# Windowed attention and two MLPs on one core: reciprocals of the sums before they are spread, copies shared by engine, first mixes on GpSimd

**Profile.** How to read it: one execution, slowest core, us unless ns; L and a number is a source line. 1 busy time by engine, 2 the same in 40 slices (tenths; PEclk the granted TensorE clock), 3 DMA queues, 4 the chain that set the end, 5 groups by cost and what they waited for, 6 DMA issues and landing times.

```text
span 584.2 us, 7597 instructions
## 1 busy us (share of the span) xinstructions
PE 540.1 (92%) x2760; PEld 435.6 (75%) x2760; DVE 256.8 (44%) x539; ACT 261.8 (45%) x506; POOL 210.6 (36%) x114
## 2 busy tenths in 40 slices
PE   4778776669999999999999999999999999999997
PEld 3656554557888878888888887888888888888886
DVE  6788876667618851331002796123234302322002
ACT  4555765554837763452221675545323222443210
POOL 2112211033443444343434433434434343434431
PEclk9899997789999999999999999999999999999999
DMA  5333472103233223233232432222332223432311
GB/s 162 101 112 108 116 240 71 50 1 112 75 105 103 77 78 104 72 108 97 83 108 86 166 109 73 90 91 76 104 107 74 100 81 110 144 108 77 104 37 72
DMA packets 55191, 56.85 MB, mean 97 GB/s; under 512 B 4464, under 2 KB 47472, under 8 KB 55152
## 3 DMA queue, kind: packets, MB, share of 16 engines
q1 hardware_dynamic: 51552, 53.19, 29.7%
q10 hardware_dynamic: 3600, 3.16, 1.6%
HBM read 53.19 MB, written 3.15 MB: 96 GB/s over the span
## 4 chain that ended last, share of the span: by engine, by line
PE 84%; DVE 6%; issue 4%; ACT 3%; DMA 1%; DVEq 0%; SPq 0%; ACTq 0%
PE bank L522 13%; PE bank L577 8%; PE bank L509 8%; PE bank L576 8%; PE bank L511 8%; PE bank L580 8%; PE bank L514 5%; PE bank L516 5%; PE bank L538 4%; PE bank L541 4%; PE bank L537 4%; PE bank L476 3%; PE bank L439 3%; PE bank L456 3%; DVE scale_x L794 2%
## 5 line engine op out<-in xcount | busy, mean ns | idle before, releaser
L406 POOL TENSOR_TENSOR wlo<-raw,whi 128x1024 fp32r<-128x1024 f32 x78 | 188.4, 2416 | 255.3 <-PE bank L522 146.0
L637 ACT ACTIVATE whi<-raw 128x1024 fp32r<-128x1024 f32 x78 | 82.3, 1056 | 90.3 <-PE bank L580 90.3
L836 DVE SCALAR_TENSOR_TENSOR up_lo<-bank,up_hi 128x512 fp32r<-128x512 f32 x48 | 33.2, 692 | 109.3 <-ACT up_hi L688 109.3
L509 PE MATMUL bank<-z_hi,whi 128*128 128x512 f32 x192 | 75.9, 395 | 0.0
L577 PE MATMUL bank<-whi,up_lo 128*128 128x512 f32 x192 | 75.7, 394 | 0.0
L576 PE MATMUL bank<-whi,up_hi 128*128 128x512 f32 x192 | 75.6, 394 | 0.0
L511 PE MATMUL bank<-z_lo,whi 128*128 128x512 f32 x192 | 75.6, 394 | 0.0
L580 PE MATMUL bank<-wlo,up_hi 128*128 128x512 f32 x192 | 75.5, 393 | 0.0
L624 ACT ACTIVATE probs<-probs,ntop 128x232 f32<-128x232 f32 x96 | 45.7, 476 | 52.0 <-DVE ntop L779 52.0
L688 ACT ACTIVATE up_hi<-bank 128x512 fp32r<-128x512 f32 x48 | 28.7, 597 | 75.1 <-PE bank L522 75.1
L423 POOL TENSOR_SCALAR den<-total 128x256 f32<-128x256 f32 x24 | 20.6, 858 | 105.5 <-ACT probs L624 90.1
(11 more groups left out here) (94 smaller groups left out, 833.7 us busy)
## 6 DMA issues: line engine op xcount, KB each, us to landing
raw<-in_moe_w_ch SPq DMA_DIRECT2D x48, 512.0 KB, 3.5
raw<-in_moe_w_k SPq DMA_DIRECT2D x12, 512.0 KB, 3.4
raw<-in_moe_w_v SPq DMA_DIRECT2D x12, 512.0 KB, 3.7
v_cell<-in_v_cells SPq DMA_DIRECT2D x24, 192.0 KB, 2.4
k_cell<-in_k_cells SPq DMA_DIRECT2D x24, 180.0 KB, 3.0
q_cell<-in_q_cells SPq DMA_DIRECT2D x24, 128.0 KB, 2.6
raw<-in_moe_w_r SPq DMA_DIRECT2D x6, 512.0 KB, 3.7
out<-x_tok ACTq DMA_DIRECT2D x12, 256.0 KB, 2.3
```

The source lines that it names most:

```text
L406: po.tensor_tensor(wlo[u % 2][:, :], raw[u % NW][:, :], whi[u % NW].bitcast(F32), ALU.subtract).then_inc(w_lo, 1)
L509: pe.matmul(o, hi[:, a], z_hi[:, c, :], start=c == 0, stop=False, skip_group_check=True)
L637: ac.activation(whi[u % NW], raw[u % NW][:, :], ACT.Copy).then_inc(w_hi, 1)
```

**Starting point.**

| what | value |
|---|---|
| time, median of 3 runs | 587.42 us |
| the profiled execution's own time, its span | 585.97 us, 584.2 us |
| TensorE busy over the span | 540.1 us (92%) |
| VectorE, ScalarE, GpSimd busy | 256.8, 261.8, 210.6 us |
| TensorE busy, 0 to 120 us (six stretches of 20 us) | 12.32, 14.82, 15.06, 15.42, 13.72, 13.80 us |
| granted clock in those stretches | 1.00, 0.83, 1.00, 1.00, 0.83, 0.74 |
| TensorE busy, 150 to 584 us | 429.98 of 434.00 us, clock 1.00 |

**Reference program.**

```python
def _attn_ref(q, k, v, n_global, n_local):         # (2, 8, 768, 64), 8 global keys, 96 local
    ...
    scores = np.where(keep, scores + bias, -1000000000.0)
    a = np.exp(scores - np.max(scores, axis=-1, keepdims=True))
    a = a / (np.sum(a, axis=-1, keepdims=True) + 1e-09)
    return np.matmul(a, v)
def _moe_ref(x, mu_k, mu_r, w_k, w_v, w_r):        # x (2, 768, 512), d_ff 1024
    xk, xr = mu_k * x + (1 - mu_k) * x_prev, mu_r * x + (1 - mu_r) * x_prev
    k = np.maximum(xk @ w_k, 0.0)
    return sigmoid(xr @ w_r) * (k * k @ w_v)
def _moe2_ref(x, g_ln, w_ch1, w_ch2):              # d_ff 2048
    return x + np.maximum(layer_norm(x) * g_ln @ w_ch1, 0.0) @ w_ch2
```

**Patch.** VectorE takes the reciprocals of the sums as a 128x4 tile, GpSimd spreads them to 128x256, TensorE transposes the spread reciprocals and ScalarE copies them from PSUM to `scale_x`. ScalarE now copies the transposed probabilities of half 0 of every cell and VectorE those of half 1 (before: VectorE only half 1 of every other cell). GpSimd makes the first four key mixes and their rests, at cells 11, 14, 17 and 20 (before: ScalarE and VectorE at 17, 18, 19, 20); ScalarE still rounds them. The first three weights are loaded behind cells 8, 11 and 14 (before: all behind cell 16) and rounded in steps 14, 17 and 20 (before 18, 20, 22). The queries and keys of a cell come in one transfer.

```diff
-        MIX_AT = (17, 18, 19, 20)
+        MIX_AT, WEIGHTS_AFTER, WEIGHTS_AT = (11, 14, 17, 20), (8, 11, 14), (14, 17, 20)
...
+            sp.dma_start(qk_cell[c % 4][:, :], qk_cells[c]).then_inc(d_qk[c % 4], 16)
...
+                if c in WEIGHTS_AFTER:
+                    load_unit(sp, WEIGHTS_AFTER.index(c))
...
+        def pool_den(po, c):
+            po.wait_ge(probs_done, 4 * c + 4)
...
+            po.tensor_scalar(den[:, c % 2, :], total[:, c % 2, :], 1e-9, None, ALU.add).then_inc(den_done, 1)
+        def pool_spread(po, c):
+            po.wait_ge(recip_done, c + 1)
...
+            po.tensor_copy(recip[c % 2][:, :, :], den[:, c % 2, :].unsqueeze(2).broadcast_to([P, 4, D])).then_inc(spread, 1)
+        def pool_mix(po, n):
...
+            po.tensor_scalar(f[:, :, :], xT[:, n, :, 0:HB], omk[:, n:n + 1], None, ALU.mult).then_inc(mix_a, 1)
...
+            po.tensor_scalar(now[:, :, :], xT[:, n, :, 1:HB + 1], muk[:, n:n + 1], None, ALU.mult).then_inc(mix_b, 1)
...
+            po.tensor_tensor(f[:, :, :], f[:, :, :], now[:, :, :], ALU.add).then_inc(mix_f, 1)
...
             for c in range(CELLS):
+                pool_den(po, c)
+                if c >= 1:
+                    pool_spread(po, c - 1)
+                if c - 1 in MIX_AT:
+                    pool_mix(po, MIX_AT.index(c - 1))
+                if c - 2 in MIX_AT:
+                    pool_mix_lo(po, MIX_AT.index(c - 2))
...
             for i in range(STEPS + 1):
+                if 0 <= i - 3 < CELLS:
+                    act_scale(ac, i - 3)
                 if i < CELLS:
                     act_exp(ac, i, 0)
                     act_exp(ac, i, 1)
...
+                if 0 <= i - 1 < CELLS:
+                    act_pT(ac, i - 1)
...
+                if i in WEIGHTS_AT:
+                    act_weights(ac, WEIGHTS_AT.index(i))
...
                 if i - 1 in MIX_AT:
                     act_mix_hi(ac, 0, MIX_AT.index(i - 1), 1)
...
         def dve_x(ve, c):
...
-            ve.reciprocal(scale_x[:, :], den_view(c)).then_inc(scale_done, 1)
...
-                if 0 <= i - 1 < CELLS and on_dve(i - 1, 1):
-                    dve_pT(ve, i - 1, 1)
+                if 0 <= i - 1 < CELLS:
+                    dve_recip(ve, i - 1)
+                    dve_pT(ve, i - 1)
...
-                if i in MIX_AT:
-                    dve_mix(ve, 0, MIX_AT.index(i), 1)
-                if i - 1 in MIX_AT:
-                    dve_mix_lo(ve, 0, MIX_AT.index(i - 1), 1)
```

More of the change, by code:

```diff
@@ L16, with windowed_attention_mlp @@
 NEG_DIST = 2.0 ** 60
-def windowed_attention_mlp(nc, q, k, v, q_cells, k_cells, v_cells, n_global, n_local, mu_k, mu_r, w_k, w_v, w_r, g_ln, w_ch1, w_ch2, out):
+def windowed_attention_mlp(nc, q, k, v, qk_cells, v_cells, n_global, n_local, mu_k, mu_r, w_k, w_v, w_r, g_ln, w_ch1, w_ch2, out):
     B, H, S, D = q.shape
@@ L67, in ab @@
             return att.enter_context(nc.sbuf_tensor(name, shape, dt))
-        q_cell = [ab(f"q_cell{i}", [P, HB]) for i in range(4)]
-        k_cell = [ab(f"k_cell{i}", [P, KW]) for i in range(4)]
+        qk_cell = [ab(f"qk_cell{i}", [P, HB + KW]) for i in range(4)]
         v_cell = [ab(f"v_cell{i}", [P, 3, 2, D]) for i in range(4)]
@@ L74, in windowed_attention_mlp @@
         ntop, total = ab("ntop", [P, 2, 4]), ab("total", [P, 2, 4])
-        den, scale_x = [ab(f"den{i}", [P, 4, D]) for i in range(2)], ab("scale_x", [P, HB])
+        den, recip, scale_x = ab("den", [P, 2, 4]), [ab(f"recip{i}", [P, 4, D]) for i in range(2)], ab("scale_x", [P, HB])
+        now = ab("now", [P, B, HB])
         rel = ab("rel", [P, W])
@@ L123, in windowed_attention_mlp @@
         s_full, pv_done = ([sem(f"{n}{u}") for u in range(2)] for n in ("s_full", "pv_done"))
-        top, probs_done, pT_full, pT_act, pT_dve, den_done, den_full, scale_done, xT_done = (
-            sem(n) for n in ("top", "probs_done", "pT_full", "pT_act", "pT_dve", "den_done", "den_full", "scale_done", "xT_done"))
+        top, probs_done, pT_full, pT_act, pT_dve, den_done, recip_done, spread, spread_full, scale_done, xT_done = (
+            sem(n) for n in ("top", "probs_done", "pT_full", "pT_act", "pT_dve", "den_done", "recip_done", "spread", "spread_full", "scale_done", "xT_done"))
         chain = sem("chain")
@@ L128, in windowed_attention_mlp @@
         w_hi, w_lo, unit = sem("w_hi"), sem("w_lo"), sem("unit")
-        mix_a, mix_f, x_hi, x_lo = (sem(n) for n in ("mix_a", "mix_f", "x_hi", "x_lo"))
+        mix_a, mix_b, mix_f, x_hi, x_lo = (sem(n) for n in ("mix_a", "mix_b", "mix_f", "x_hi", "x_lo"))
         g_full = sem("g_full")
@@ L163, in x_view, with spread_view @@
             return bank[:, O_BANK[c % 2], 0:HB]
-        def den_view(c):
+        def spread_view(c):
             return bank[:, O_BANK[c % 2], HB:2 * HB]
[L168 to L172, removed]
         TABLES = [("first", 0), ("odd", 0), ("first", 1), ("odd", 1), ("first", 2), ("odd", 2), ("first", 3), ("odd", 3),
@@ L201, in g_bank, with x_ready @@
             return bank[:, use % 4, :]
+        def x_ready(blk, c):
+            return blk * PAIRS + NP + c + 1
         GEN_START = 1 + 4 + 1 + NT + H + 2
@@ L370, in load_cell @@
                     sp.wait_ge(s_full[u], 2 * (c - 3))
-            sp.dma_start(q_cell[c % 4][:, :], q_cells[c]).then_inc(d_qk[c % 4], 16)
-            sp.dma_start(k_cell[c % 4][:, :], k_cells[c]).then_inc(d_qk[c % 4], 16)
+            sp.dma_start(qk_cell[c % 4][:, :], qk_cells[c]).then_inc(d_qk[c % 4], 16)
             if c >= 4:
@@ L393, in sync @@
                 load_cell(sp, c)
-                if c == 16:
-                    for u in range(NW):
-                        load_unit(sp, u)
+                if c in WEIGHTS_AFTER:
+                    load_unit(sp, WEIGHTS_AFTER.index(c))
             branch(sp, load_flag(sp), general_sync)
@@ L399, in sync, with pool_mix_lo @@
                 load_unit(sp, u)
+        def pool_den(po, c):
+            po.wait_ge(probs_done, 4 * c + 4)
+            if c >= 2:
+                po.wait_ge(spread, c - 1)
+            po.tensor_scalar(den[:, c % 2, :], total[:, c % 2, :], 1e-9, None, ALU.add).then_inc(den_done, 1)
+        def pool_spread(po, c):
+            po.wait_ge(recip_done, c + 1)
+            if c >= 2:
+                po.wait_ge(spread_full, c - 1)
+            po.tensor_copy(recip[c % 2][:, :, :], den[:, c % 2, :].unsqueeze(2).broadcast_to([P, 4, D])).then_inc(spread, 1)
+        def pool_mix(po, n):
+            f = x_f[n % 2]
+            po.wait_ge(om_done, 2)
+            po.wait_ge(xT_done, x_ready(0, n))
+            if n >= 2:
+                po.wait_ge(x_lo, n - 1)
+            po.tensor_scalar(f[:, :, :], xT[:, n, :, 0:HB], omk[:, n:n + 1], None, ALU.mult).then_inc(mix_a, 1)
+            if n:
+                po.wait_ge(mix_f, n)
+            po.tensor_scalar(now[:, :, :], xT[:, n, :, 1:HB + 1], muk[:, n:n + 1], None, ALU.mult).then_inc(mix_b, 1)
+            po.wait_ge(mix_a, n + 1)
+            po.wait_ge(mix_b, n + 1)
+            po.tensor_tensor(f[:, :, :], f[:, :, :], now[:, :, :], ALU.add).then_inc(mix_f, 1)
+        def pool_mix_lo(po, n):
+            po.wait_ge(x_hi, n + 1)
+            po.tensor_tensor(xm_lo[:, n, :], flat(x_f[n % 2][:, :, :]), xm_hi[:, n, :].bitcast(F32), ALU.subtract).then_inc(x_lo, 1)
         def pool_weights(po, u):
@@ L418, in gpsimd @@
             for c in range(CELLS):
[L419 to L424, removed]
+                pool_den(po, c)
[5 more added lines that the diff above has]
+                    pool_mix_lo(po, MIX_AT.index(c - 2))
+            pool_spread(po, CELLS - 1)
+            po.wait_ge(spread, CELLS)
             pool_weights(po, 0)
@@ L432, in pe_scores @@
         def pe_scores(pe, c):
-            pe.wait_ge(d_qk[c % 4], 32 * (c // 4 + 1))
+            pe.wait_ge(d_qk[c % 4], 16 * (c // 4 + 1))
             if c:
@@ L438, in pe_scores @@
                     head = slice(u * D, (u + 1) * D)
-                    pe.matmul(score_view(j, u), q_cell[c % 4][head, j * P:(j + 1) * P], k_cell[c % 4][head, j * P:j * P + WG], start=True, stop=True
+                    pe.matmul(score_view(j, u), qk_cell[c % 4][head, j * P:(j + 1) * P], qk_cell[c % 4][head, HB + j * P:HB + j * P + WG], start=True, stop=True
                               ).then_inc(s_full[u], 1)
@@ L449, in pe_prob_transposes @@
                 pe.wait_ge(probs_done, 4 * c + 2 * j + 2)
[L450 to L453, removed]
+                if c:
+                    pe.wait_ge(pT_dve if j else pT_act, c)
                 for u in range(2):
@@ L457, in pe_prob_transposes, with pe_spread @@
                 ins.then_inc(pT_full, 1)
[L459 to L469, removed]
+        def pe_spread(pe, c):
+            pe.wait_ge(spread, c + 1)
             if c >= 2:
@@ L472, in pe_weighted @@
             for j in range(2):
+                ins = pe.transpose(spread_view(c)[:, j * P:(j + 1) * P], recip[c % 2][:, 2 * j:2 * j + 2, :].rearrange("p u d -> p (u d)"), ident[:, :])
```

(55 more changed lines are left out.)

**Effect.** The edit saved 1.4% of the run time.

The changed kernel takes 578.18 us (median of 4 runs, 578.06 to 578.75) against 586.91 us before (585.82 to 587.67); the ratio is 0.9855, with a 95% interval of 0.9835 to 0.9874. That is 8.7 us less. The forecast was 2.7 us less: the direction and the range hold, the gain is three times the forecast one.

The account below looks back on a forecast made before the run. Attention steps were taken as bound by a loop through ScalarE once the reciprocal leaves: 85 + 4 + 20 + 2.5 + 3 = 114.5 us against 117.2 before, so 2.7 us less, 584.7 us in all, range 576 to 591.

Parts of the forecast that it names:

- A loop over VectorE and ScalarE with the reciprocal sets the step before, and a loop through ScalarE after: Attention steps: without the 1.75 us reciprocal, ScalarE's exponentials, copies, multiply and first extreme take 3.7 us, 85 us for 23.
- 4 us more for the first steps: First attention steps: their tables and the slow clock add 4 us to the 85 us.
- Each mix holds ScalarE up until GpSimd is done: Steps with mixes: ScalarE, in order, waits to round GpSimd's mix before the next scale; 4.3 to 5.7 us each, 20 for four.
- Parts of the mix: GpSimd in a mix step: spread about 0.9 us, two products of 128x512 at 0.8 to 1.5 each, sum about 1.2.
- Roundings of weights: Attention steps: three roundings of weights add about 2.5 us.
- 3 us for TensorE's lower clock after the gaps: Attention steps: gaps leave TensorE at the lower clock for a while, about 3 us.

**Why the prediction was right in direction and three times too small.**

The main cause is the reciprocal. With the 128x256 reciprocal on VectorE put back alone the kernel took 587.31 us, as long as the kernel before (587.89 beside it); with it taken as 128x4 the kernel takes 578.18. With the old sharing of the copies put back alone it took 581.84, so the copies are the smaller part. The narrow reciprocal and the copies shared one per engine, without the rest of the change, took 560.52 us against 588.24 before, 27.7 us less. The rest of the change gave some 18 of these back, nearly all by the mixes on GpSimd: with these alone back on ScalarE and VectorE the changed kernel took 561.43.

Point by point:

- *A loop over VectorE and ScalarE with the reciprocal sets the step before, and a loop through ScalarE after: 3.7 us a step, 85 us for 23.* Right. Before, it was VectorE's list above all: an undisturbed step was 3.50 us without a wait of VectorE's, or 4.98 with a copy and a wait for the transposes. The trace of the changed kernel shows 3.65 us, 84.0 us for 23, made of the very pieces named: four exponentials, one copy, the scale, the multiply, one extreme.
- *4 us more for the first steps, with their tables and slow clock.* Too much; this is one of the two mis-sized terms. The first three took 0.9 us more than 3.65 us each. The distance tables of the next two fit into the time in which VectorE now waits for ScalarE (44.3 us over the attention; with the wide reciprocal put back such tables made a step 0.76 us longer), and two early steps that took 6.75 and 7.11 us before, the second with TensorE at the lower clock, take 4.76 and 3.65.
- *Each mix holds ScalarE up until GpSimd is done: 4.3 to 5.7 us, 20 us for four.* Right: 9.10 - 3.65 = 5.45 us each, 21.8 us. The mechanism holds too: with the rounding one step later in ScalarE's list the time fell to 563.43 us, with GpSimd's work unchanged. What the prediction did not see is that a mix is far cheaper on ScalarE and VectorE: 1.66 us each, with the mixes alone put back there.
- *Parts of the mix: a spread of 0.9 us, products of 0.8 to 1.5, a sum of 1.2.* The spread took 0.40, the products 1.57 each, just above the upper bound, the sum 1.26; with 0.63 for the rounding that is 5.43 us. A spread priced 0.5 us too high and products priced too low offset each other in part. The Trainium skill, in "GPSIMD Engine Reference", section 3.1, gives 769 ns for 512 elements as the best case of a tight loop without branching; the trace's products of 128x512 with a scalar for each partition took twice that, and the measurement decides.
- *Roundings of weights: 2.5 us.* Right: 0.95 us in each of three steps.
- *3 us for TensorE's lower clock after the gaps.* This is the other mis-sized term: nothing came of it. After a stall of ScalarE TensorE did run at 1.2 GHz (weighting 1.97 instead of 1.10 us), but it had done the scores and transposes of the next step before the gap, and the step behind the stall took 3.65 us all the same.

In sum 84.0 + 0.9 + 21.8 + 2.9 + 0 = 109.6 us, against 109.5 in the trace and 114.5 in the forecast. The step that failed is the two allowances, 4 + 3 us for the first steps and the slow clock, which were added to a loop that already held: 0.9 us came of them. Without them the sum would have been 107.5 us, 2 below the trace. Outside these steps 1.0 us was lost at the start and 1.2 us won behind the last cell. The steps account for 5 of the 6.5 us between 584.7 and 578.18; the other 1.5 are that the forecast starts from the median of 587.42 us, and the execution in the trace took 585.97.

On why a narrow reciprocal is worth so much: at 128x256 it took 1751 ns, and a multiply of the same size on the same engine 426. The Trainium skill, in "VectorE: DVE Perf Modes", section "First, the fixed hardware budget", says that a reciprocal is an iterative division with a repeat count of 8; the trace agrees so far as it is four times as dear as the multiply.

**What to carry to other kernels.**

Take a dear elementwise function before the broadcast, not behind it, and then look for the loop that sets the step next; here it was ScalarE's, and its length could be added up from the rows of the kernel before to within 0.05 us. Before work goes to an idle engine, ask who waits for its result and what stands behind that wait in an in-order list: GpSimd had time for the mixes, but ScalarE's wait for them cost three times what the mixes cost as ScalarE's and VectorE's own work. Add an allowance for the slow clock only where the engine that sets the step comes to wait for TensorE: in the changed kernel the slow clock after the stalls cost nothing, with the wide reciprocal put back up to 1.85 us in a step, with the old sharing of the copies put back about 0.8 us in one step.

**What the runs showed of the hardware.**

- The clock makes a step bounded by VectorE worse than its list. With the wide reciprocal in the changed kernel, TensorE waits 1.3 to 1.9 us for VectorE in every other of the early steps, then runs at 1.2 GHz for a while (transposes 1.96 instead of 1.09 us), VectorE waits 1.2 to 1.4 us for the transposes, and a step takes 5.74 or 5.95 us instead of 4.10. The ten runs of that kernel go with the clock by and large: 584.75 us at a mean granted clock of 0.985, 589.84 to 590.86 us in the three at 0.965, but also 590.84 at 0.974.
- One large transfer in place of two delayed small ones on another queue. The counts of global and local keys, 1 KB each, landed 4.3 and 4.5 us after their issue instead of 3.3 and 3.5, and cell 0 began at 9.01 instead of 8.01 us. With one transfer of queries and keys it began at 8.94 to 9.10 us in five kernels, with two at 8.01 and 7.95. No run shows what in the queues does it.
- GpSimd copied a 128x4 tile spread to 128x256 in 397 ns; adding a constant to the same spread had taken 858 ns in the kernel before.
